# The down matmuls of a fused attention and MLP kernel in two pairs of parts a step, each part sorted by width

### What does this kernel compute?

```
phi(x) = [exp(p), exp(-p)],  p = x@w_phi - max|x@w_phi|
x = (phi(q) (phi(k)^T v)) / (phi(q) . sum phi(k) + 1e-6)   # per head
for layer 1: h = x @ w_in   (512 -> 2048);  g = h if h > 0 else exp(h) - 1;      x = g @ w_out (2048 -> 512)
for layer 2: h = x @ w_in;                   g = h * clip(h + 3, 0, 6) / 6;      out = g @ w_out
```

### What was edited?

TensorE's order in a step becomes first, second, down 0, down 1, sixth, fifth, seventh, down 2, down 3, fourth, third. Inside a part all six matmuls of 512 columns come first and then all six of 256; before, the two widths took turns under the same weights. The orders of ScalarE and VectorE follow: ScalarE takes its second and third taps earlier and the splits of a block change later; VectorE takes the last block's copy one step earlier (i == 1 instead of 2), its low parts and sums before keep_c22, and the sums of the next x one a step over four steps instead of all four in one.

```diff
--- before.py
+++ after.py
@@ -662,24 +662,20 @@
                 g_split(q - 1)
                 if real and i == 0:
                     xo_split(x, B22)
-                if q == 2:
+                if real:
                     tap(q, 1)
                 if st.fresh(q - 1):
                     d_split(q - 1)
+                if real:
+                    tap(q, 2)
+                if st.fresh(q + 2):
+                    w_split(q + 2, 0)
+                if real and i == 1 and x > 0:
+                    keep_out(x - 1)
                 if change:
                     xo_split(x + 1, B21)
-                if real and q > 2:
-                    tap(q, 1)
-                if st.fresh(q + 2):
-                    w_split(q + 2, 0)
-                if change:
                     xo_split(x + 1, T2)
                     xo_split(x + 1, T1)
-                if real and i == 1 and x > 0:
-                    keep_out(x - 1)
-                if real:
-                    tap(q, 2)
-                if change:
                     xo_split(x + 1, T3)
                 if real:
                     keep_c21(q)
@@ -793,7 +789,7 @@
                     split_hi(p + 1, 1)
                 keep_kv(p)
 
-            def x_sums(x):
+            def x_sums(x, piece):
 
                 if x >= n_blocks:
                     dve.wait_ge(out_act, 2 * (x - n_blocks + 1))
@@ -806,12 +802,16 @@
                     dve.wait_ge(xo_lo_pool, st.low(0, T4))
                 n = 4 * (x - 1)
                 add = nc.vector.tensor_tensor
-                add(operand(x, T1), x_half(x, 0, 1), x_half(x, 0, 0), ALU.subtract).then_inc(x_sum_dve, 1)
-                add(operand(x, T3), x_half(x, 1, 1), x_half(x, 0, 1), ALU.subtract).then_inc(x_sum_dve, 1)
-                dve.wait_ge(x_sum_dve, n + 1)
-                add(operand(x, T2), x_half(x, 1, 1), operand(x, T1), ALU.subtract).then_inc(x_sum_dve, 1)
-                dve.wait_ge(x_sum_dve, n + 3)
-                add(operand(x, T4), x_half(x, 1, 0), operand(x, T2), ALU.subtract).then_inc(x_sum_dve, 1)
+                if piece == 0:
+                    add(operand(x, T1), x_half(x, 0, 1), x_half(x, 0, 0), ALU.subtract).then_inc(x_sum_dve, 1)
+                elif piece == 1:
+                    dve.wait_ge(x_sum_dve, n + 1)
+                    add(operand(x, T2), x_half(x, 1, 1), operand(x, T1), ALU.subtract).then_inc(x_sum_dve, 1)
+                elif piece == 2:
+                    dve.wait_ge(x_sum_dve, n + 2)
+                    add(operand(x, T4), x_half(x, 1, 0), operand(x, T2), ALU.subtract).then_inc(x_sum_dve, 1)
+                else:
+                    add(operand(x, T3), x_half(x, 1, 1), x_half(x, 0, 1), ALU.subtract).then_inc(x_sum_dve, 1)
 
             def w_sums(q):
 
@@ -932,35 +932,32 @@
                 g_low(q - 1)
                 if real and i == 0 and x > 0:
                     xo_low(x, B22)
-                if real and i == 2 and x > 0:
-                    keep_out(x - 1)
                 if st.fresh(q + 1):
                     w_low(q + 1, 1)
                 if st.fresh(q - 1):
                     d_low(q - 1)
                 if change:
                     xo_low(x + 1, B11)
+                if st.fresh(q + 2):
+                    w_sums(q + 2)
+                if i >= ff_pairs - 5 and i < ff_pairs - 1 and x + 1 < LAYERS * n_blocks:
+                    x_sums(x + 1, i - (ff_pairs - 5))
+                if st.fresh(q + 2):
+                    w_low(q + 2, 0)
+                if real:
+                    keep_c22(q)
+                if real and i == 1 and x > 0:
+                    keep_out(x - 1)
+                if change:
                     xo_low(x + 1, B21)
                     xo_low(x + 1, T2)
-                if q == 2:
-                    keep_c22(q)
-                if st.fresh(q + 2):
-                    w_sums(q + 2)
-                if i == ff_pairs - 2 and x + 1 < LAYERS * n_blocks:
-                    x_sums(x + 1)
-                if real and q > 2:
-                    keep_c22(q)
-                if st.fresh(q + 2):
-                    w_low(q + 2, 0)
-                if change:
                     xo_low(x + 1, T1)
                 if real:
                     keep_c12(q)
-                if change:
-                    xo_low(x + 1, T3)
                 if q < st.per_layer:
                     clip(q)
                 if change:
+                    xo_low(x + 1, T3)
                     xo_low(x + 1, T4)
 
             final = LAYERS * n_blocks - 1
@@ -1099,9 +1096,10 @@
                     else:
                         pe.wait_ge(out_dve, 2 * x)
                 cols = slice(k * P, (k + 1) * P)
-                for r in range(2):
-                    for m, (s, g) in enumerate(((1, g_hi), (0, g_hi), (0, g_lo))):
-                        for n, (at, piece) in enumerate(out_pieces(k)):
+                wide_first = sorted(enumerate(out_pieces(k)), key=lambda piece: piece[1][1].start - piece[1][1].stop)
+                for n, (at, piece) in wide_first:
+                    for r in range(2):
+                        for m, (s, g) in enumerate(((1, g_hi), (0, g_hi), (0, g_lo))):
                             opens = not (k % 2 == 1 and n == 0)
                             last = nc.tensor.matmul(out_ps[:, at:at + piece.stop - piece.start],
                                                     d_ring[:, q % RING, s, r, cols], g[:, q % 2, r, piece],
@@ -1199,14 +1197,14 @@
                     up_first(q)
                     up_second(q)
                     down(q - LAG, 0)
+                    down(q - LAG, 1)
                     up_sixth(q)
                     up_fifth(q)
-                    down(q - LAG, 1)
                     up_seventh(q)
                     down(q - LAG, 2)
+                    down(q - LAG, 3)
                     up_fourth(q)
                     up_third(q)
-                    down(q - LAG, 3)
 
 
 def kernel(q, k, v, w_phi, moe_w_in, moe_w_out, moe2_w_in, moe2_w_out):
```

### What does the profiler show before the change?

One profiled execution on the slowest core, in us unless ns is written; L12 is line 12 of the kernel. 1 busy time (PEld: TensorE's weight loads), 2 busy tenths in 40 slices (PEclk: granted clock), 3 DMA queues, 4 the chain that ended last, 5 costly groups with the idle time before them and its releaser, 6 DMA issues.

```text
span 982.2 us, 15493 instructions
## 1 busy us (share of the span) xinstructions
PE 974.3 (99%) x6210; PEld 918.5 (94%) x6210; DVE 533.9 (54%) x705; ACT 407.8 (42%) x541; POOL 89.3 (9%) x68
## 2 busy tenths in 40 slices
PE   9999999999999999999999999999999999999998
PEld 8999999998999999999999999999999999999997
DVE  5666677647667643456344575756634245433332
ACT  4334445545545442334423264544533234333322
POOL 2222376530000000000000000000000000000000
PEclk9999999999999999999999999999999999999999
DMA  5222222372867573544545236575865563536411
GB/s 157 82 79 62 63 76 81 101 282 95 312 238 277 217 319 141 213 168 186 196 159 226 95 140 239 219 293 197 307 278 212 206 235 131 224 146 272 149 55 65
DMA packets 45605, 176.59 MB, mean 180 GB/s; under 512 B 23408, under 2 KB 23536, under 8 KB 33264
## 3 DMA queue, kind: packets, MB, share of 16 engines
q1 hardware_dynamic: 45408, 175.65, 47.9%
q10 hardware_dynamic: 144, 0.20, 0.1%
HBM read 124.98 MB, written 50.86 MB: 179 GB/s over the span
## 4 chain that ended last, share of the span: by engine, by line
PE 95%; DVE 2%; ACT 1%; issue 0%; DMA 0%; DVEq 0%; ACTq 0%
PE out_ps L1106 40%; PE up_ps L1080 35%; PE qn_ps L1041 6%; PE kv_ps L1012 6%; PE proj_ps L980 5%; PE qn_ps L1028 2%; PE kv_ps L1015 1%; PE qn_ps L1050 1%; DMA qk_raw<-qk 0%; ACT g_hi L568 0%; DVE g_lo L856 0%; DVE d_ring L841 0%; ACT xo_hi L525 0%; DVE t_up L865 0%; DVE t_up L848 0%
## 5 line engine op out<-in xcount | busy, mean ns | idle before, releaser
L1080 PE MATMUL up_ps<-xo_hi,w_ring 128*128 128x384 f32 x1344 | 375.1, 337 | 1.2 <-ACT taps L575 0.4
L1106 PE MATMUL out_ps<-g_hi,d_ring 128*128 128x512 f32 (+1 forms) x1536 | 333.3, 339 | 0.0
L1106 PEld LDWEIGHTS out_ps<-g_hi,d_ring 128*128 128x128 f32 x1536 | 251.9, 188 | 26.6
L1080 PEld LDWEIGHTS up_ps<-xo_hi,w_ring 128*128 128x128 f32 x1344 | 246.1, 188 | 7.5 <-issue 2.8
L1080 PE MATMUL up_ps<-xo_lo,w_ring 128*128 128x384 f32 x672 | 225.9, 336 | 0.0
L1106 PE MATMUL out_ps<-g_lo,d_ring 128*128 128x512 f32 (+1 forms) x768 | 197.7, 339 | 0.0
L575 ACT ACTIVATE taps<-up_ps 128x384 f32<-128x384 f32 x144 | 70.6, 490 | 200.2 <-PE up_ps L1080 199.5
L1106 PEld LDWEIGHTS out_ps<-g_lo,d_ring 128*128 128x128 f32 x768 | 131.6, 189 | 18.0
L1080 PEld LDWEIGHTS up_ps<-xo_lo,w_ring 128*128 128x128 f32 x672 | 126.3, 188 | 3.8
L856 DVE TENSOR_TENSOR g_lo<-t_up,g_hi 128x1536 fp32r<-128x1536 f32 x48 | 84.4, 1759 | 49.0 <-ACT g_hi L568 49.0
L883 DVE TENSOR_TENSOR h_up<-taps,up_ps 128x384 f32<-128x384 f32 x48 | 26.6, 554 | 119.8 <-PE up_ps L1080 119.8
(11 more groups left out here) (91 smaller groups left out, 913.9 us busy)
## 6 DMA issues: line engine op xcount, KB each, us to landing
w_ring<-up_split SPq DMA_DIRECT2D x32, 1792.0 KB, 7.5
d_ring<-down_split SPq DMA_DIRECT2D x32, 1024.0 KB, 7.8
up_split<-w_ring SPq DMA_DIRECT2D x16, 1792.0 KB, 6.7
down_split<-d_ring SPq DMA_DIRECT2D x16, 1024.0 KB, 9.0
qk_raw<-qk SPq DMA_DIRECT2D x32, 320.0 KB, 4.0
w_raw<-w_up SPq DMA_DIRECT2D x16, 512.0 KB, 8.7
d_raw<-w_down SPq DMA_DIRECT2D x16, 512.0 KB, 7.0
v_ones<-v SPq DMA_DIRECT2D x16, 320.0 KB, 3.6
```

The lines of the kernel that those rows point to most:

```text
L1080: last = nc.tensor.matmul(up_ps[:, bank, 0:HALF], w_ring[:, q % RING, s, cols], o[:, b, k, :], start=(first and m == 0), stop=(m == 5), sk ...
L1106: last = nc.tensor.matmul(out_ps[:, at:at + piece.stop - piece.start], d_ring[:, q % RING, s, r, cols], g[:, q % 2, r, piece], start=(i == ...
```

### What were the times without the change?

| | |
|---|---|
| time, median of three (us) | 983.94 (983.9 to 983.98) |
| profiled execution: time, span (us) | 984.01, 982.2 |
| TensorE matmuls busy | 974.3 us, 99% |
| VectorE, ScalarE, GpSimd busy | 54%, 42%, 9% |
| chain that ended last | TensorE 95%: down matmuls 40%, up matmuls 35% |
| down matmuls (L1106) | 2304, of them 768 with g_lo |
| up matmuls (L1080) | 2016 |

### What did the forecast say?

TensorE, busy for 99% of the span, was taken to bound the kernel; 984 us before, minus 8 for closer matmuls, plus 2 for tighter waits, gave 978 us, range 968 to 985.

### Faster or slower?

New time over old: 0.9929, so faster.

The changed kernel took 976.2 us (median of four, 976.1 to 979.45) beside 983.96 us for the kernel before: ratio 0.9929, 95% interval 0.9909 to 0.995, so 7.8 us faster. The forecast was 978 us.

A forecast was written before the change was run, and what follows sets the result against it.

The forecast's parts named there:

- The price of a pair of widths: Down parts: one 512 and one 256 matmul cost 353 ns in turn, 348 in runs; 1,152 pairs give 6 us.
- the 8 us that went into the sum: Down parts: the gain taken for matmuls in runs of one width, between estimates of 6 and nearer 14 us.
- an upper figure of 14: Down parts: gain nearer 14 us if a 512 matmul pays only the excess of a 384 one.
- The pairing itself gives nothing: TensorE's switches between down and up work: they show no gap, so putting down parts in pairs gains nothing.
- the cost of tighter waits: TensorE's up products: 2 us allowed in all, mostly in steps with fresh weights or a block change.
- three waits: Second tap before seventh product, last ScalarE copy before next first, last VectorE sum before next second: one product, 1.05 us, hides each.
- the strongest way to a slower kernel: The three waits before up products end some 0.15 us late each in 46 steps: 21 us against 8, about 997 us.

### Why was the prediction right, and where its steps were not?

**The main cause.** The gain comes from putting matmuls of equal width next to each other. With that order alone, and the four down parts left apart, the kernel took 975.74 us against 984.06, as much as the whole change (976.2 against 983.96). A part of twelve matmuls went from 2.114 to 2.072 us; 4 x 46 parts make 7.7 us of it. With the parts in pairs as well, as in the changed kernel, the down parts gave 5.1 of the 7.8 us (8.455 to 8.345 us a step) and the up products 2.7 (7.364 to 7.305). TensorE is busy for 99% of the span, so time could come from little but closer starts.

**The price of a pair of widths: right, its halves by luck.** The prediction took 353 ns for a 512 and a 256 in turn and estimated 348 in runs. The changed kernel shows 347.7. Its two halves were each some 5 ns off and cancelled, which is luck: 234 ns estimated for a 512, 229.1 measured; 114 ns for a 256, taken from one stretch of the attention stage, 118.6 measured. With the order alone the pair of widths takes 345 ns, a 512 at 227. By this price 1,152 pairs give 6 us; the 8 us that went into the sum were a choice between these 6 and an upper figure of 14, for which no working is given. The reading that carried the sum was that start-to-start distances in one stretch of the trace (a run of 256 in the attention stage) price an order that stands nowhere yet.

**"The pairing itself gives nothing": wrong as a step, harmless in the sum.** The prediction saw no gap in the timeline where down and up work meet, and set that to zero. With the pairing and the engines' new orders alone the kernel took 980.08 us, 4.0 us less. There is no idle gap to see, but the matmuls around such a meeting stand a few ns further apart: in the kernel before, a product of six between two parts took 1.057 us, while in the changed kernel the second and third product of a row of three take 1.040 each. The pairing leaves two such meetings of a part with a product behind it in a step, where there were four.

On top of the sorted parts the pairing and the new orders are worth nothing. They save some 46 ns a step in the products (7.350 to 7.305 us), of which some 32 are waits that the new orders of VectorE and ScalarE took away (see the cost of tighter waits), and they give back 56 ns in the parts, because in a pair the second run of 512 stands behind a run of 256 and takes 1.39 us in place of 1.36. Measured, 976.2 and 975.74 us, ratios to before whose intervals overlap. With both runs of 512 ahead of both runs of 256 that is not given back: a pair then takes 4.153 us in place of 4.172, and the kernel took 974.57 us.

**The cost of tighter waits: over-sized.** The prediction allowed 2 us for three waits that have one product, 1.05 us, to hide in, and the strongest way to a slower kernel was that each ends 0.15 us late in 46 steps. It did not happen. In the changed kernel's timeline the last sum of a step and the rows around it:

```profile
597.01 0.55 DVE L883 TENSOR_TENSOR h_up<-taps,up_ps 128x384 f32<-128x384 f32 x1 [2.45 <-PE up_ps L1077]
597.64 1.58 ACT L561 ACTIVATE t_up<-h_up,half_col 128x1536 f32<-128x1536 f32 x1 [1.19 <-DVE h_up L883]
598.72 0.34 PE L1077 MATMUL up_ps<-xo_hi,w_ring 128*128 128x384 f32 x1
```

The sum ends at 597.56. The second product, which waits for it, has its last matmul at 598.72, so by five distances of 174 ns its first stood at 597.85: 0.29 us to spare. VectorE had waited 2.45 us for this, so it was free when the product ended. This is one step and one of the three waits; for the rest, the list of TensorE's waits shows none from 240 us on. The kernel before did have such waits: all four sums for the next x stood in one step, ahead of a sum that TensorE needed. Its timeline:

```profile
308.12 0.96 DVE L814 TENSOR_TENSOR x_sum<-xT,x_sum 128x768 f32<-128x768 f32 x1
...
309.00 0.55 DVE L878 TENSOR_TENSOR h_up<-taps,up_ps 128x384 f32<-128x384 f32 x1
...
309.70 0.41 PE L1080 MATMUL up_ps<-xo_hi,w_ring 128*128 128x384 f32 x1 [0.27 <-DVE h_up L878]
```

With the order in a part alone, where VectorE and ScalarE keep their old orders, these waits are longer (from the lists of TensorE's waits, before and then with that order: us in total, times, longest):

```profile
PE up_ps L1080 <- DVE h_up L878: 0.3, 1, 0.3
...
PE up_ps L1080 <- DVE h_up L878: 0.8, 3, 0.5
```

The distances of starts show it too. Inside the products from 240 us on, those above 195 ns exceed the usual 174 by 1.1 us in all before (7 of them), by 1.8 us with the order in a part alone (8) and by 0.3 us in the changed kernel (4). So the new orders of the engines, by this reading, were a gain of some 0.9 us where the prediction had a cost of 2. They were not run by themselves.

**The sum.** 984 - 8 + 2 = 978 came close to 976.2 us because the mechanism was right, closer starts on an engine without gaps, and because two errors met. The 8 us for the widths were 5.1 in the down parts of the changed kernel (8.3 is what the order in a part gives by itself). The up products, for which the sum had a cost of 2 us, gave 2.7: 0.9 from fewer waits and the rest from closer starts at fewer meetings with down work. That these errors nearly cancelled is luck.

**What is open.** Why a 512 takes 235 ns among 256 and 227 among its like is not shown. The price of a PSUM bank change is excluded (227 ns with a change at each matmul), and so is that of loading the same weights twice in a row (4.153 us a pair where a third of the loads repeat, 4.152 where none does). What TensorE does between two widths, the trace does not show.

### What carries over to other kernels?

Where TensorE is busy throughout, price an order by the distance of starts, matmul by matmul, and not by busy time or gaps: a few ns on each of 2,304 matmuls were 8 us here with nothing idle. If a tile must be cut into unequal widths, issue the pieces in runs of one width; three in a run already gave most of it, and PSUM banks may take turns meanwhile. Try each half of a double change alone, since their gains may be the same time twice.

### What did the runs show of the hardware?

- A matmul's distance to the next depends on its neighbours' widths at an unchanged granted clock of 1.00 (2.4 GHz): 512 columns 227 ns in a run behind 384 and 235 in turn with 256; 256 columns 113 to 120 in a run and 117 in turn. Changes of PSUM bank and repeated weights are not the reason (see what is open). Every matmul here has its own weight load. The Trainium skill, "TensorE: Matmul & The Clock Gate", section "Back-to-back issue gap", gives 518 cycles (216 ns) for 512 columns and 262 (109 ns) for 256, by width alone, for a matmul it calls isolated; for a stream of weight loads and matmuls it says that both set the spacing, and gives about 131 ns for 512 columns. The traces agree with neither figure for 512: the spacing here is 11 to 20 ns wider than 216, and no single one is below 224.
- A run of six 512 behind a run of six 256 took 1.39 us in the mean in the second part of a pair, where the 256 themselves stood behind 512, and 1.38 in a lone part, where they stood behind 384, against 1.36 behind 384 directly. So the width right ahead does not settle it alone; what else does was not separated.
- In one execution the granted clock fell to 0.50 (1.2 GHz) for some 7 us at 15 us, after a stretch in which TensorE was busy for 3.17 of 4 us; it cost that execution 3.3 us against its like.
